# Layer-two token loads issued from ScalarE's queue, in steps five to eight of the preceding run

## The chip, the cores and the metric
One core of one Trainium2 chip. The metric is the device time of one execution in microseconds; a kernel is judged by the median of its runs. The core has five engines that run their own instruction streams and meet at semaphores: TensorE (matmul), VectorE, ScalarE, GpSimd and SyncE. TensorE's clock can be granted at 2.4 or 1.2 GHz. DMAs are issued from an engine's instruction stream and are carried out by 16 DMA engines.

## The reference
Channel attention over 6016 tokens of 256 channels, then two feed-forward layers of width 2048. All data are float32.

```python
qn = q / (norm(q, axis=1) + 1e-06);  kn = k / (norm(k, axis=1) + 1e-06)
a = softmax(kn.T @ qn / tau)                      # 256 x 256
x = v @ a                                         # 6016 x 256
h = x @ w_in;   g = s * relu(h)**2 + b;           x = g @ w_out       # layer one
h = x @ w2_in;  g = max(h, 0) + alpha * min(h, 0);  out = g @ w2_out  # layer two
```

## The kernel before
After the attention matrix is folded into layer one's input weights, the kernel walks over the tokens in 12 runs: runs 0 to 5 are layer one, runs 6 to 11 layer two. A run takes a pair of token tiles of 512 columns (448 in runs 5 and 11). Every float32 operand is split in a high part (`x_hi`, `ws_hi`, ...) and a low part (`x_lo`, ...), and each product is three matmul passes: high by high, low by high, high by low (L428 to L430).

A run has 8 steps (`STEPS`), each for two blocks of 128 hidden channels. The first product of a step is done in the Strassen-Winograd way, with 7 products instead of 8 (`PROD`): their token operands are the 7 sums in `x_hi[run % 2]` and `x_lo[run % 2]`, in the order `X_ORDER`. TensorE's order in a step is A11, A12, project C11, S2, S1, project C22, S3, project C21, project C12, A22, S4, where a `project` multiplies a gated block of the step before with the output weights (6 matmuls) and each other one is 3 matmuls: 45 matmuls a step. The engines around it:

- ScalarE copies partial products out of PSUM (`s1` after A11, `u2` after S2, `u3` after S3), makes the high part of each gated block (`g_high`), and ends each step with `c21`, which waits for A22 (`m4_done`) and for VectorE to be through with the old block (`g_split`). In layer one `c21` is a relu and, after a wait for it, a square; in layer two it is one copy.
- VectorE adds the pieces (`sum_of`), applies the gate and makes the low parts (`g_low`). S4 waits for its sum for C22.
- In steps 4 to 8 counted from run 5's start, the weights are exchanged for those of layer two: SyncE loads four pieces of a block (`load_w2`, L330), GpSimd merges them (L397 to L400), ScalarE makes the high part (`ws_high`, L611) and VectorE the low part (`ws_low`, L810); likewise for the output weights (L322, L625, L821). Two temporaries are in turn used for `load_w2`, so that block 10's load waits for `ws_low` of block 8.

Layer one's result is turned back into the 7 sums and stored to DRAM at the beginning of the next run (`store_x2`, L308); layer two's runs load it again (L316): 14 DMAs of 256 KB a run (224 KB for run 11), high and low part of each sum. There are two buffers, so that the loads for run r + 1 can go once run r - 1 is through (`m3_done`) and its tokens are stored (`x2_stored`). The first product of a layer-two run waits for all 14 (L437):

```python
if j == 0 and layer(run) == 1 and s == A11:
    pe.wait_ge(x_loaded[run % 2], 16 * 2 * PROD * ((run - PAIRS) // 2 + 1))
```

All of these DMAs are issued by SyncE, in the order in which its code has them: in run 5 `store_x2(4)`, `load_x(6)`, then the weight loads; in run 6 `store_x2(5)`, `load_x(7)`; from run 7 on `load_x(run + 1)` and then the output stores of the run before.

Of the kernel before, what the change touches and what calls it, by code (L numbers as in the profile page):

```python
# [21 lines left out]
PAIRS = 6  # L22
LAST_TILE = (N - (PAIRS - 1) * 2 * TILE) // 2
STEPS = NF // 2
PROD = 7
RUNS = 2 * PAIRS
# [6 lines left out]
X_ORDER = (0, 4, 6, 1, 3, 2, 5)  # L33
# [30 lines left out]
def width(run):  # L64
    return LAST_TILE if run % PAIRS == PAIRS - 1 else TILE
# [6 lines left out]
def wait(eng, sem, count):  # L72
    if count > 0:
        eng.wait_ge(sem, count)


def build(nc, q, k, v, tau, moe_w_in, moe_w_out, moe_s, moe_b, moe2_w_in, moe2_w_out, moe2_alpha, out):
    q_rows = q[0].rearrange("(p r) c -> p r c", p=P)
    k_rows = k[0].rearrange("(p r) c -> p r c", p=P)
    x2_dram = nc.dram_tensor("x2_dram", (PAIRS, PROD, 2, P, TILE), F32, kind="Internal").ap()  # L80
# [11 lines left out]
    with ExitStack() as ctx:  # L92
        def sem(name):
            return ctx.enter_context(nc.semaphore(name))
# [5 lines left out]
        def at(name, offset, shape, dt):  # L100
            return nc.alloc_sbuf_tensor_at(name, [P] + shape, dt, offset=arena + offset)
# [5 lines left out]
        x_hi = [at(f"x_hi{i}", 88 * K + 28 * K * i, [PROD, TILE], F32R) for i in range(2)]  # L107
        x_lo = [at(f"x_lo{i}", 102 * K + 28 * K * i, [PROD, TILE], F32R) for i in range(2)]
# [75 lines left out]
        x_loaded = [sem(f"x_loaded{i}") for i in range(2)]  # L184
# [41 lines left out]
        x2_stored = sem("x2_stored")  # L226
# [6 lines left out]
        m3_done = sem("m3_done")  # L233
# [16 lines left out]
        def f32(ap):  # L250
            return ap.bitcast(F32)

        def layer(run):
            return run // PAIRS
# [31 lines left out]
        @block.sync  # L286
        def _(sp):
            def load_chunk(i):
                slot, r = i % RAW, ROWS_OF[i]
                wait(sp, squares_done, i - RAW + 1)  # L290
                wait(sp, qk_used, i - RAW + 1)
                for a, rows in enumerate((q_rows, k_rows)):
                    sp.dma_start(qk_raw[:, slot, a, 0:r, :], rows[:, ROW_AT[i]:ROW_AT[i] + r, :])\
                        .then_inc(qk_loaded[slot], 16)

            def load_v(pair, t):
                wait(sp, v_turned, 2 * CB * pair + CB * t)
                js = width(pair) // SQ
                src = v_squares(pair, t)
                for g in range(G):  # L300
                    sp.dma_start(v_raw[g * SQ:(g + 1) * SQ, 0:js * CB, :], src[g]).then_inc(v_loaded, 16)  # L301

            def store_x2(run):
                w = width(run)
                for i, s in enumerate(X_ORDER):
                    sp.wait_ge(out_split, PROD * run + i + 1)
                    for part, x in enumerate((x_hi, x_lo)):
                        sp.dma_start(x2_dram[run, s, part, :, 0:w], f32(x[run % 2][:, s, 0:w])).then_inc(x2_stored, 16)  # L308

            def load_x(run):  # L310
                w = width(run)
                sp.wait_ge(x2_stored, 16 * 2 * PROD * min(run - 1, PAIRS))
                sp.wait_ge(m3_done, STEPS * (run - 1))
                for s in X_ORDER:
                    for part, x in enumerate((x_hi, x_lo)):
                        sp.dma_start(f32(x[run % 2][:, s, 0:w]), x2_dram[run - PAIRS, s, part, :, 0:w]).then_inc(x_loaded[run % 2], 16)  # L316

            def load_wo(i):
                wait(sp, wo_split, i - 1)
                if i >= 2:  # L320
                    sp.wait_ge(wsum_added, 2 * min(i - 1, STEPS))
                sp.dma_start(wo_raw[:, i % 2, :, :], wo_rows[i // STEPS][i % STEPS]).then_inc(wo_loaded[i % 2], 16)  # L322

            def load_w2(j):
                if j == 0:
                    sp.wait_ge(v_turned, 2 * CB * PAIRS)
                if j >= 2:
                    sp.wait_ge(ws_split, STEPS + j - 1)
                for b, h, slot in ((0, 0, A11), (0, 1, S4), (1, 0, A12), (1, 1, A22)):
                    sp.dma_start(w2_tmp[j % 2][:, slot, :], w2_blocks[b, h, j]).then_inc(w2_loaded[j % 2], 16)  # L330

            def store_y(run, n):
                t, b = y_order(run)[n]
                sp.wait_ge(y_turned, 4 * (run - PAIRS) + n + 1)
                dst = out_squares(run - PAIRS, t)
                for g in range(G):
                    sp.dma_start(dst[b, g], by_squares(y_sq[g * SQ:(g + 1) * SQ, CB * t + b, 0:width(run)]))\
                        .then_inc(y_stored, 16)

            for i in range(CHUNKS):  # L340
                load_chunk(i)
            load_v(0, 0)
            for b in range(CB):
                sp.dma_start(stage[:, b, :], moe_w_in[b * P:(b + 1) * P, :]).then_inc(win_loaded[b], 16)
            load_wo(0)
            load_wo(1)
            load_v(0, 1)
            for run in range(PAIRS):
                if run + 1 < PAIRS:
                    load_v(run + 1, 0)  # L350
                if run == 0:
                    for i in range(2, STEPS):
                        load_wo(i)
                if run == PAIRS - 1:
                    for i in range(2):
                        load_wo(STEPS + i)
                        load_w2(i)
                if run > 0:
                    store_x2(run - 1)
                if run + 1 < PAIRS:  # L360
                    load_v(run + 1, 1)
            load_x(PAIRS)
            for i in (2, 4):
                load_w2(i)
                load_w2(i + 1)
                load_wo(STEPS + i)
                load_wo(STEPS + i + 1)
            load_w2(6)
            load_w2(7)
            load_wo(STEPS + 6)  # L370
            load_wo(STEPS + 7)
            store_x2(PAIRS - 1)
            load_x(PAIRS + 1)
            for run in range(PAIRS + 1, RUNS):
                if run + 1 < RUNS:
                    load_x(run + 1)
                for n in range(4):
                    store_y(run - 1, n)
            for n in range(4):
                store_y(RUNS - 1, n)  # L380
            sp.wait_ge(y_stored, 16 * G * 4 * PAIRS)
# [185 lines left out]
        def _(sc):  # L567
# [69 lines left out]
            def c21(run, j):  # L637
                n, w = run * STEPS + j, width(run)
                if layer(run) == 1:
                    copy(run, j, m4_done, g_split[C21], cb[:, C21, :], 1, c21_read)  # L640
                    return
                c = cb[:, C21, 0:w]
                sc.wait_ge(m4_done, n + 1)
                wait(sc, g_split[C21], n)
                sc.activation(c, h_a[n % 2][:, 0:w], ACT.Relu).then_inc(c21_read, 1)
                sc.wait_ge(c21_read, n + 1)
                sc.activation(c, c, ACT.Square).then_inc(g_done[C21], 1)
# [7 lines left out]
            def take_out(run, t, b):  # L655
# [9 lines left out]
                else:  # L665
# [2 lines left out]
                    wait(sc, y_turned, 4 * (run - PAIRS))  # L668
                    sc.activation(y_raw[:, CB * t + b, 0:w], acc[t][:, b, 0:w], ACT.Copy).then_inc(y_act, 1)

            def splits(run, j, part):
                if 0 < run <= PAIRS:
                    for i in OUT_HI.get(j, ((), ()))[part]:
                        out_high(run - 1, i)
                if run + 1 < PAIRS:
                    for i in NEXT_HI.get(j, ((), ()))[part]:
                        x_high(run + 1, i)

            def step(run, j):
                n = run * STEPS + j  # L680
                copy(run, j, m1_done, sum_done[C11], s1, 0, s1_done)
                if n > 0:
                    g_high(n - 1, C21)
                    g_high(n - 1, C12)
                g_high(n, C11)
                copy(run, j, m6_done, sum_done[C12], u2, 0, u2_done)
                for i in ws_at(n):
                    ws_high(i)
                for i in wo_at(n):
                    wo_high(i)  # L690
                splits(run, j, 0)
                copy(run, j, m7_done, sum_done[C22], u3, 1, u3_done)
                splits(run, j, 1)
                if j == 0 and run > 0:
                    for b in range(CB):
                        take_out(run - 1, 0, b)
                g_high(n, C22)
                if j == 0 and run > 0:
                    take_out(run - 1, 1, 0)
                c21(run, j)  # L700

            sc.wait_ge(consts_ready, 1)
            sc.activation(unused[:, 0:1], ones[:, 0:1], ACT.Sqrt)
            for i in range(CHUNKS):
                slot, part, r = i % RAW, i % 2, ROWS_OF[i]
# [328 lines left out]
```

## Time and profile before

| what | value |
|---|---|
| median of 3 runs | 1071.3 us (1070.34 to 1072.33) |
| the profiled execution | 1070.1 us, span 1068.3 us |
| TensorE matmuls | 1032.1 us busy (97%), x4579 |
| VectorE | 856.6 us (80%) |
| ScalarE | 607.5 us (57%) |
| GpSimd | 40.9 us (4%) |
| mean granted TensorE clock | 0.985 |
| DMA | 77.04 MB, mean 72 GB/s |

The span runs from the first to the last instruction of one profiled execution; its rows are times from the span's start. In the rows PE is TensorE's matmuls, PEld its weight loads, DVE VectorE, ACT ScalarE, POOL GpSimd and SPq SyncE's issuing of DMAs. L316 is line 316 of the kernel. The seven runs from 5 on begin near 483.6, 566.7, 650.8, 732.4, 814.0, 895.6 and 977.2 us.

### The profile page before, as it was taken

The numbers are of one execution on the slowest core, as the hardware profiler recorded it, in microseconds if no ns is written. First come the engines' busy times: TensorE is split into PE (matmuls) and PEld (weight loads), VectorE is DVE, ScalarE is ACT, GpSimd is POOL, SyncE is SP. The second block draws the span as 40 slices with busy tenths as digits, with TensorE's granted clock in tenths as the row PEclk, the third lists the DMA queues.
The fourth block names the chain that finished last, engine by engine and source line by source line (L and its number), as shares of the span: only waits on it lengthen the run. The fifth ranks groups of instructions, "written<-read, shape, count | busy, mean of one in ns | idle before, by whom it ended". The sixth has DMA issues, their size and how long they took to land.

```text
span 1068.3 us, 13360 instructions
## 1 busy us (share of the span) xinstructions
PE 1032.1 (97%) x4579; PEld 862.8 (81%) x4579; DVE 856.6 (80%) x1308; ACT 607.5 (57%) x1014; POOL 40.9 (4%) x61
## 2 busy tenths in 40 slices
PE   8879999999999999999979999999999999999995
PEld 6757888888888888888967788888888888888994
DVE  5888998888788798798879978778777777877874
ACT  5565666566567567566656545445445455455452
POOL 1101100000000000020041000000000000000000
PEclk9988999999999999999989999999999999999998
DMA  9721111310410410510740434104104103100201
GB/s 352 236 43 30 40 21 45 114 20 22 137 20 3 156 18 1 164 31 1 264 122 10 146 114 148 30 1 148 30 1 148 31 1 127 34 1 2 38 1 34
DMA packets 136228, 77.04 MB, mean 72 GB/s; under 512 B 102608, under 2 KB 114912, under 8 KB 135904
## 3 DMA queue, kind: packets, MB, share of 16 engines
q1 hardware_dynamic: 136032, 76.18, 23.9%
q8 instruction: 36, 0.59, 0.2%
q14 instruction: 32, 0.26, 0.1%
q0 software_dynamic: 128, 0.01, 0.0%
HBM read 48.44 MB, written 27.72 MB: 71 GB/s over the span
## 4 chain that ended last, share of the span: by engine, by line
PE 88%; DVE 4%; DMA 2%; SPq 2%; issue 1%; ACT 1%; POOL 0%; DVEq 0%; ACTq 0%
PE acc L428 15%; PE acc L430 15%; PE acc L429 15%; PE hab L428 8%; PE hab L429 8%; PE hab L430 8%; PE hcd L428 6%; PE hcd L430 6%; PE hcd L429 6%; PE acc L500 2%; SPq L301 1%; DMA stage<-in_moe_w_in_dram 1%; DMA qk_raw<-in_k_dram 1%; SPq L316 1%; DVE cb L836 1%
## 5 line engine op out<-in xcount | busy, mean ns | idle before, releaser
L653 ACT ACTIVATE g_hi<-cb 128x512 fp32r<-128x512 f32 (+1 forms) x384 | 233.6, 620 | 237.6 <-DVE cb L851 132.6
L428 PE MATMUL acc<-g_hi,wo_hi 128*128 128x512 f32 (+1 forms) x768 | 296.5, 386 | 0.3 <-DVE g_lo L857 0.3
L429 PE MATMUL acc<-g_lo,wo_hi 128*128 128x512 f32 (+1 forms) x768 | 296.2, 386 | 0.0
L430 PE MATMUL acc<-g_hi,wo_lo 128*128 128x512 f32 (+1 forms) x768 | 296.1, 386 | 0.0
L857 DVE TENSOR_TENSOR g_lo<-cb,g_hi 128x512 fp32r<-128x512 f32 (+1 forms) x384 | 245.3, 679 | 54.0 <-ACT g_hi L653 53.1
L428 PEld LDWEIGHTS acc<-g_hi,wo_hi 128*128 128x128 f32 x768 | 144.4, 188 | 27.6 <-DVE g_lo L857 0.6
L429 PEld LDWEIGHTS acc<-g_lo,wo_hi 128*128 128x128 f32 x768 | 144.5, 188 | 27.1
L430 PEld LDWEIGHTS acc<-g_hi,wo_lo 128*128 128x128 f32 x768 | 144.4, 188 | 27.1
L428 PE MATMUL hab<-x_hi,ws_hi 128*128 128x512 f32 (+1 forms) x384 | 149.5, 389 | 11.3 <-ACT u L635 10.5
L851 DVE SCALAR_TENSOR_TENSOR cb<-cb,alph 128x512 f32<-128x512 f32 (+1 forms) x192 | 142.1, 740 | 20.3 <-ACT cb L635 14.2
L429 PE MATMUL hab<-x_lo,ws_hi 128*128 128x512 f32 (+1 forms) x384 | 148.6, 387 | 0.0
L430 PE MATMUL hab<-x_hi,ws_lo 128*128 128x512 f32 (+1 forms) x384 | 148.3, 386 | 0.0
L428 PE MATMUL hcd<-x_hi,ws_hi 128*128 128x512 f32 (+1 forms) x288 | 112.3, 390 | 1.8 <-DVE cb L836 1.3
L839 DVE SCALAR_TENSOR_TENSOR cb<-hcd,sign,u 128x512 f32<-128x512 f32 (+1 forms) x96 | 70.4, 734 | 53.4 <-issue 53.4
L429 PE MATMUL hcd<-x_lo,ws_hi 128*128 128x512 f32 (+1 forms) x288 | 111.6, 388 | 0.0
L430 PE MATMUL hcd<-x_hi,ws_lo 128*128 128x512 f32 (+1 forms) x288 | 111.6, 387 | 0.0
L847 DVE SCALAR_TENSOR_TENSOR cb<-cb 128x512 f32<-128x512 f32 (+1 forms) x144 | 98.8, 686 | 4.9
L428 PEld LDWEIGHTS hab<-x_hi,ws_hi 128*128 128x128 f32 x384 | 72.4, 189 | 28.5 <-ACT u L635 13.1
L635 ACT ACTIVATE u<-hab,sign 128x512 f32<-128x512 f32 (+1 forms) x96 | 64.6, 673 | 51.4 <-PE hab L430 51.4
L836 DVE TENSOR_TENSOR cb<-hcd,u 128x512 f32<-128x512 f32 (+1 forms) x96 | 64.9, 676 | 31.1 <-issue 18.6
L635 ACT ACTIVATE u<-hab 128x512 f32<-128x512 f32 (+1 forms) x96 | 56.2, 586 | 50.0 <-PE hab L430 50.0
L430 PEld LDWEIGHTS hab<-x_hi,ws_lo 128*128 128x128 f32 x384 | 72.5, 189 | 13.5
(121 smaller groups left out, 950.0 us busy)
## 6 DMA issues: line engine op xcount, KB each, us to landing
x_dram<-x_hi SPq DMA_DIRECT2D x35, 256.0 KB, 2.6
x_dram<-x_lo SPq DMA_DIRECT2D x35, 256.0 KB, 2.8
x_hi<-x_dram SPq DMA_DIRECT2D x35, 256.0 KB, 4.8
x_lo<-x_dram SPq DMA_DIRECT2D x35, 256.0 KB, 5.1
qk_raw<-in_q_dram SPq DMA_DIRECT2D x10, 512.0 KB, 10.3
qk_raw<-in_k_dram SPq DMA_DIRECT2D x10, 512.0 KB, 11.5
v_raw<-in_v_dram SPq DMA_DIRECT2D x40, 128.0 KB, 3.3
out_dram<-y_sq SPq DMA_DIRECT2D x80, 64.0 KB, 2.2
```

The lines of the kernel that those rows point to most:

```text
L301: sp.dma_start(v_raw[g * SQ:(g + 1) * SQ, 0:js * CB, :], src[g]).then_inc(v_loaded, 16)
L428: pe.matmul(dst, w_hi, m_hi, start=start, stop=False, skip_group_check=True)
L429: pe.matmul(dst, w_hi, m_lo, start=False, stop=False, skip_group_check=True)
L430: return pe.matmul(dst, w_lo, m_hi, start=False, stop=stop, skip_group_check=True)
L500: mm = pe.matmul(s_acc[:, b, 0:C], qk_raw[:, i % RAW, 1, r, b * P:(b + 1) * P], qk_raw[:, i % RAW, 0, r, :], start=(i == 0 and r == 0), st ...
L635: sc.activation(dst[:, 0:w], h_a[n % 2][:, 0:w], ACT.Copy, scale=scale).then_inc(done, 1)
L653: sc.activation(g_hi[:, blk, 0:w], cb[:, blk, 0:w], ACT.Copy).then_inc(g_hi_done[blk], 1)
L836: ve.tensor_tensor(out_, bank[:, 0:w], part[:, 0:w], ALU.add).then_inc(sum_done[blk], 1)
L839: ve.scalar_tensor_tensor(out=out_, in0=bank[:, 0:w], scalar=sign[:, f:f + 1], in1=part[:, 0:w], op0=ALU.mult, op1=ALU.add).then_inc(sum_d ...
L847: ve.scalar_tensor_tensor(out=c, in0=c, scalar=0.0, in1=c, op0=ALU.max, op1=ALU.mult)\
L851: ve.scalar_tensor_tensor(out=c, in0=c, scalar=alph[:, f:f + 1], in1=c, op0=ALU.mult, op1=ALU.max)\
L857: ve.tensor_tensor(g_lo[:, blk, 0:w], cb[:, blk, 0:w], f32(g_hi[:, blk, 0:w]), ALU.subtract)\
```

## The change
The function `load_x` and its calls leave SyncE's stream. ScalarE gets it instead, one load at a time: four loads behind `c21` in steps of index 4, 5 and 6, two in the step of index 7, in each of runs 5 to 10, for the run that follows. The first of the 14 has the same two waits as before. Nothing else is changed.

```diff
-            def load_x(run):
-                w = width(run)
-                sp.wait_ge(x2_stored, 16 * 2 * PROD * min(run - 1, PAIRS))
-                sp.wait_ge(m3_done, STEPS * (run - 1))
-                for s in X_ORDER:
-                    for part, x in enumerate((x_hi, x_lo)):
-                        sp.dma_start(f32(x[run % 2][:, s, 0:w]), x2_dram[run - PAIRS, s, part, :, 0:w]).then_inc(x_loaded[run % 2], 16)
...
                 if run + 1 < PAIRS:
                     load_v(run + 1, 1)
-            load_x(PAIRS)
             for i in (2, 4):
                 load_w2(i)
                 load_w2(i + 1)
...
             store_x2(PAIRS - 1)
-            load_x(PAIRS + 1)
             for run in range(PAIRS + 1, RUNS):
-                if run + 1 < RUNS:
-                    load_x(run + 1)
                 for n in range(4):
                     store_y(run - 1, n)
...
+            loads = [(s, x, part) for s in X_ORDER for part, x in enumerate((x_hi, x_lo))]
+            loads_at = {4: loads[0:4], 5: loads[4:8], 6: loads[8:12], 7: loads[12:14]}
+
+            def load_x(run, s, x, part):
+                w = width(run)
+                if (s, part) == (X_ORDER[0], 0):
+                    sc.wait_ge(x2_stored, 16 * 2 * PROD * min(run - 1, PAIRS))
+                    sc.wait_ge(m3_done, STEPS * (run - 1))
+                sc.dma_start(f32(x[run % 2][:, s, 0:w]), x2_dram[run - PAIRS, s, part, :, 0:w])\
+                    .then_inc(x_loaded[run % 2], 16)
...
                 c21(run, j)
+                if PAIRS <= run + 1 < RUNS:
+                    for s, x, part in loads_at.get(j, ()):
+                        load_x(run + 1, s, x, part)
```

## Rows read from the trace of the kernel before

**Rows 1.** The page's first part: busy us, share of the span, instructions.
```profile
PE 1032.1 (97%) x4579; PEld 862.8 (81%) x4579; DVE 856.6 (80%) x1308; ACT 607.5 (57%) x1014; POOL 40.9 (4%) x61
```

**Rows 2.** Windows, run 7: length, busy us (instructions) per engine, TensorE clock, DMA share, GB/s.
```profile
650.80:732.40 81.60, 81.60 (x361) 67.57 (x361) 62.92 (x92) 41.93 (x68) 0.00 (x0) 1.00 0.20 59
```

**Rows 3.** Who waited for whom, whole span: us in total, times, longest us.
```profile
ACT ws_hi L611 <- POOL w_tmp L400: 5.9, 2, 4.2
PE hab L428 <- ACT u L635: 10.5, 5, 6.4
```

**Rows 4.** Timeline of SyncE's issues, run 5: start us, duration us, what.
```profile
523.59 0.32 SPq L316 DMA_DIRECT2D x_hi<-x_dram  x1
...
530.31 3.82 SPq L330 DMA_DIRECT2D w_tmp<-in_moe_w_in_dram  x8
```

**Rows 5.** Timeline of GpSimd, run 5; in brackets idle before and its releaser.
```profile
537.21 0.46 POOL L397 TENSOR_TENSOR w_tmp<-w_tmp 128x128 f32<-128x128 f32 x1 [68.98 <-DMA w_tmp<-in_moe_w_in_dram]
```

**Rows 6.** Timeline of ScalarE, run 5, steps 4 and 5.
```profile
531.31 0.58 ACT L647 ACTIVATE cb<-cb 128x448 f32<-128x448 f32 x1
531.79 0.53 ACT L635 ACTIVATE s<-hab 128x448 f32<-128x448 f32 x1
...
534.41 0.53 ACT L635 ACTIVATE u<-hab 128x448 f32<-128x448 f32 x1
```

**Rows 7.** Timeline of VectorE, run 5, steps 4 and 5.
```profile
525.36 2.09 DVE L810 TENSOR_TENSOR ws_lo<-w_tmp,ws_hi 128x896 fp32r<-128x896 f32 x2 [0.33 <-ACT ws_hi L611]
...
532.62 0.62 DVE L836 TENSOR_TENSOR cb<-hcd,s 128x448 f32<-128x448 f32 x1
```

**Rows 8.** Timeline of TensorE, run 5: first matmul of S4 in steps 4 and 5.
```profile
529.63 0.47 PE L428 MATMUL hcd<-x_hi,ws_hi 128*128 128x448 f32 x1 [0.25 <-DVE cb L836]
...
546.25 0.74 PE L428 MATMUL hcd<-x_hi,ws_hi 128*128 128x448 f32 x1
```

**Rows 9.** Timeline of TensorE, run 8, step 0: first matmul of A11, of S2.
```profile
732.23 0.39 PE L428 MATMUL hab<-x_hi,ws_hi 128*128 128x512 f32 x1
...
734.95 0.39 PE L428 MATMUL hab<-x_hi,ws_hi 128*128 128x512 f32 x1
```

**Rows 10.** Timeline of ScalarE, end of run 7 and start of run 8.
```profile
730.69 0.63 ACT L653 ACTIVATE g_hi<-cb 128x512 fp32r<-128x512 f32 x1 [1.66 <-DVE cb L851]
731.75 0.69 ACT L635 ACTIVATE cb<-hab,sign 128x512 f32<-128x512 f32 x1 [0.42 <-PE hab L430]
...
736.69 0.68 ACT L635 ACTIVATE u<-hab,sign 128x512 f32<-128x512 f32 x1
```

**Rows 11.** Timeline of VectorE, run 8, step 0: the sum for C11.
```profile
734.59 0.75 DVE L839 SCALAR_TENSOR_TENSOR cb<-hcd,sign,s 128x512 f32<-128x512 f32 x1
```

**Rows 12.** Line 316: ns min/median/max; landing of first pair at 732.4, then 895.6 us.
```profile
L316 SPq DMA_DIRECT2D x_hi<-x_dram x42: 319/432/1564, 523.6 to 902.4; - x42
...
DMA to landing us min/median/max: 2.7/2.8/3.0
...
DMA to landing us min/median/max: 2.5/2.6/2.7
```

**Rows 13.** Timelines of ScalarE and TensorE where run 6 begins.
```profile
567.71 0.58 ACT L647 ACTIVATE cb<-cb 128x448 f32<-128x448 f32 x1
566.74 0.40 PE L428 MATMUL hab<-x_hi,ws_hi 128*128 128x512 f32 x1
```

**Rows 14.** TensorE after idle time: two windows (PEclk is third from the end), three timeline rows.
```profile
80.60:87.00 6.40, 5.81 (x14) 4.55 (x15) 4.87 (x8) 3.38 (x6) 1.80 (x2) 0.50 0.17 41
545.00:548.00 3.00, 3.00 (x8) 2.23 (x9) 2.32 (x5) 0.97 (x2) 2.81 (x6) 0.50 0.61 165
...
79.17 0.50 PE L428 MATMUL hab<-x_hi,ws_hi 128*128 128x512 f32 x1 [1.72 <-ACT u L635]
81.19 0.79 PE L428 MATMUL hcd<-x_hi,ws_hi 128*128 128x512 f32 x1 [1.05 <-DVE cb L836]
...
582.83 0.50 PE L428 MATMUL hab<-x_hi,ws_hi 128*128 128x512 f32 x1 [0.77 <-ACT u L635]
```

## The prediction
> **What bounds the kernel now.** The page's busy shares come first: TensorE's matmuls are busy for 97% of the span [rows 1]. A windows view by run then shows how firmly. From 650.80 to 732.40 us, which is run 7, the matmul engine is busy in all 81.60 us at full clock, 360 matmuls at 0.227 us (the row counts one at the edge), while VectorE works for 62.9 us and ScalarE for 41.9 [rows 2]. Runs 8 to 10 have the same row. So in layer two every microsecond that TensorE stands is a microsecond of the total, and nothing but TensorE standing costs anything. The third view is who waited for whom: TensorE waited 10.5 us for ScalarE's copy into `u`, 6.4 us of it at once, and ScalarE itself waited 5.9 us for GpSimd's merge of the layer-two weights [rows 3]. That single hole is in run 5, and the change touches its cause.
>
> **The hole in run 5.** SyncE's timeline shows why GpSimd was late. The first token load of layer two is issued at 523.59 and the first weight piece behind the 14 loads at 530.31 [rows 4]; GpSimd starts its merge at 537.21 [rows 5], and ScalarE, which starts the copy into `u` at 534.41 [rows 6], has to wait 5.9 us for two blocks behind it [rows 3]. Without the loads in front, SyncE would wait for the split of weight block 8 only (`load_w2(2)` waits for that), which VectorE ends near 526.4 [rows 7]; eight pieces at 0.48 each are out by 530.3, and the first block's merge could be over near 532.5, the second's near 534.5, both before ScalarE asks. So the 5.9 us of waiting go, and with them the rest of the half-clock time that followed: TensorE ran at half clock until about 548, and the 1.75 us after the step's last product at 546.25 [rows 8] lose half, 0.9 us. Gain 6.8 us. What is late next is the ordinary chain of these steps: the last product of step 4 already waits 0.25 us for VectorE's sum [rows 8], behind ScalarE's splits.
>
> **ScalarE's queue in run 5.** Four issues now stand behind `c21` in steps 4, 5 and 6. I take SyncE's durations: 0.32 for the first, 0.43 for the others and 0.05 between them, 1.8 us for four (14 take 6.7 us) [rows 4, 12]. In layer one `c21` ends with the square, which starts at 531.31; I let the issues start 0.05 later, while the square runs. They end at 533.1, so the copy into `s` that started at 531.79 [rows 6] starts 1.3 us later, and its sum on VectorE, at 532.62 [rows 7], 1.1 us later. TensorE has no slack in these steps, so I charge 1.1 us in each of steps 5, 6 and 7: 3.3 us. Run 5 nets -3.5 us; its bounds are -6.8 (issues hidden) and +1.5 (issues twice as long).
>
> **ScalarE's queue in layer two.** In run 7's last step `c21` starts at 731.75 [rows 10]. Four issues behind it would run from 731.80 to 733.6; the copy into `s` then ends at 734.3 (0.69 each), and its sum on VectorE, which is in the middle of a chain of its own, starts at 734.59 anyway [rows 11]; S2 on TensorE starts at 734.95 [rows 9]. The next margin is thinner: `u` starts at 736.69, is through at 737.37, and S3 starts twelve matmuls behind S2, at 737.67 [rows 9, 10], but `u` hangs on the gate on VectorE, which isn't moved. So 15 steps at zero; the other bound is 0.5 us each (issues half as long again), +7.5 us.
>
> **The last two loads of each run.** This is the expensive part. Before, all 14 were issued at the start of the preceding run, 80 us ahead. Now the last two are issued after `c21` of step 7, and `c21` is nearly the last thing of a run: its input is done when only S4 (three matmuls) is left before the next run's first product, which needs all 14 loads. The first product starts at 732.23 [rows 9], 0.48 us after `c21` starts. A pair of loads issued onto idle DMA engines lands 2.7 and 3.0 us after its issues, the second issue 0.37 us after the first [rows 12]. So 731.80 + 0.37 + 3.0 = 735.17, and TensorE stands 2.94 us. That holds for the four boundaries from 6/7 to 9/10: 11.8 us. The narrower loads for run 11 land in 2.7 us [rows 12]: 2.64 us. At 5/6 `c21` is late and has its square, started at 567.71, against a first product at 566.74 [rows 13]: 567.76 + 3.37 - 566.74 = 4.39 us. Together 18.8 us of standing that nothing can hide, since TensorE executes in order and had no slack to give back. The Trainium skill's page "DMA: Bandwidth & Descriptors", section "Anatomy of one DMA", gives a transfer 2.0 us plus its bytes over 436 GB/s (measured on another issuing path); for 256 KB that is an estimate of 2.6 us, which would make the sum some 2.4 us smaller. The trace's 3.0 decides.
>
> **The clock.** TensorE's granted clock has fallen after standing. After 1.72 and 1.05 us of idle with three matmuls between them it was 0.50 (1.2 GHz instead of 2.4) for 6.4 us, half of which is lost, 3.2 us; after the 6.4 us hole TensorE worked 3.0 us at 0.50, a loss of 1.5 us; a single hole of 0.77 us was followed by no slower matmul [rows 14]. A hole of 2.9 to 4.4 us lies between. I take 1.5 us at each of six boundaries, by the row of the single hole; the bounds are 0 and 3.2. That is 9.0 us (0 to 19.2).
>
> **What SyncE does with the free time.** Output stores now go ahead of where the loads stood. Nobody waited for them in the trace, and the stores of run 5's tokens, which ScalarE's first wait in run 6 needs, are issued in steps 2 and 3, before it. Nothing.
>
> **The sum.** -3.5 + 18.8 + 9.0 + 0 = +24.3 us. The profiled execution took 1070.1 us (span 1068.3 and 1.8 around it), so 1094.4; the median of the runs shown is 1.2 higher, and on it the forecast is 1095.6, said as 1096.
>
> **Rivals.**
> A, the forecast: DMA issues keep their place in ScalarE's order and start when `c21` starts. 1096 us; 1087 to 1112 with the bounds of clock and issue time put to it (clock 0: 1086.6; clock 3.2 each: 1105.8, and up to 7.5 more if the issues disturb layer two). Chance 0.65.
>
> B, the issues start earlier than `c21`: they go as soon as the instruction ahead of it has started, at 730.69 [rows 10], since `c21` may sit waiting for its product without holding the issue back. Then each boundary is 1.06 us shorter: 1.88 four times, 1.58 and 3.3 give 12.4; holes this short cost less clock, 0.5 each, 3.0; run 5's issues are nearly hidden, -6. Together +9.4, 1081 us. For it: nothing in the code makes a load wait for `c21`. Against: the wait for `g_split[C21]` stands between the two. Chance 0.18. The Trainium skill, "Perfetto Trace Analysis", section "Sequencer Loop", says that engine instructions are pushed into a queue and wait there, while control instructions start in the sequencer; read literally that is this rival, and no row here has a DMA issued from ScalarE to test it.
>
> C, an issue holds ScalarE twice as long as SyncE (0.87 instead of 0.43). Four then end at 735.2, the sum for C11 and S2 are late by 1.1 us in each of 15 steps (17 us), the boundaries grow by 0.45 each (2.7) and run 5 by 5: +49, 1120 us. For it: SyncE's own issues stretch to 1.56 us once. Against: the median of 42 is 0.43. Chance 0.10.
>
> D, the other side: the issues run so far ahead that the last pair is out by 732.23 - 3.37 = 728.86 us. Then no boundary stalls, and what remains is run 5's gain: -6.5, 1065 us. It decides at that instant, 1.8 us before the instruction that precedes `c21` has started [rows 10]; for that ScalarE would have to pass two of its own waits. Chance 0.05. The remaining 0.02 is gain and loss cancelling.
>
> **How the numbers follow.** A change below about 0.2% (2.1 us) can't be told from none here. A, B and C are all slower: 0.93. D is faster: 0.05. Same: 0.02. The range 1080 to 1112 holds A nearly whole and most of B; C and D are left out.
>
> **What would show it.** Right: in the waits of TensorE, `hab` at L428 waits for a DMA into `x_hi` or `x_lo` six times, some 19 us in all, longest at 5/6; granted clock 0.5 after them; no 6.4 us wait for `u`; GpSimd's third merge near 531 instead of 537; the copy into `s` in steps 5 to 7 starts right behind the fourth issue; run 7's 81.6 us becomes 84.5 to 88. The pair's issue time against `c21`'s start separates A from B, the issue durations separate A from C. Wrong: runs 7 to 10 still at 81.6 us (D), or steps 5 to 7 of each layer-two run longer than 10.2 us (C). The weakest term is the clock.

## The result and the profile after

| | before | after |
|---|---|---|
| median | 1071.2 us (1070.3 to 1072.3, 4 runs) | 1093.1 us (1090.4 to 1093.9, 4 runs) |
| the profiled execution | 1070.1 us, span 1068.3 | 1090.4 us, span 1088.6 |

The ratio is 1.020 (95% interval 1.018 to 1.022): 22 us slower. The profiled execution of after is the fastest of its four, so its own difference, 20.3 us, is a little under that of the medians.

The first view is who waited for whom on TensorE, from 150 us on: us in total, times, longest. The 6.4 us wait for `u` of [rows 3] is gone. In its place stands the DMA of `x_lo`, five times, and one wait of 4.1 us which the trace can't name.

```profile
PE hab L416 <- DMA x_lo<-x_dram: 13.7, 5, 2.8
PE hab L416 <- issue: 4.4, 2, 4.1
```

TensorE's timeline gives the first matmul of runs 6 to 11; the figure in brackets is the idle time before it, and the line answers to the first of [rows 9] and the second of [rows 13].

```profile
567.40 0.76 PE L416 MATMUL hab<-x_hi,ws_hi 128*128 128x512 f32 x1 [4.07 <-issue]
656.27 0.47 PE L416 MATMUL hab<-x_hi,ws_hi 128*128 128x512 f32 x1 [2.85 <-DMA x_lo<-x_dram]
740.93 0.77 PE L416 MATMUL hab<-x_hi,ws_hi 128*128 128x512 f32 x1 [2.78 <-DMA x_lo<-x_dram]
826.88 0.47 PE L416 MATMUL hab<-x_hi,ws_hi 128*128 128x512 f32 x1 [2.74 <-DMA x_lo<-x_dram]
911.53 0.77 PE L416 MATMUL hab<-x_hi,ws_hi 128*128 128x512 f32 x1 [2.79 <-DMA x_lo<-x_dram]
997.29 0.44 PE L416 MATMUL hab<-x_hi,ws_hi 128*128 128x448 f32 x1 [2.54 <-DMA x_lo<-x_dram]
```

Read the differences of the starts against the 81.6 us of [rows 2]. Runs 7 and 9, at full clock, take 84.66 and 84.65 us, 3.05 more: one hole (a hole is idle time of TensorE). Runs 8 and 10 take 85.95 and 85.76. The durations say why: 0.77 where the others have 0.47, since these two begin at half clock, and so does run 6. A window right behind the hole at 740.93 (the eighth column is the granted clock) shows 0.50, 1.2 GHz:

```profile
741.50:743.70 2.20, 2.20 (x7) 1.72 (x6) 0.00 (x0) 1.11 (x3) 0.00 (x0) 0.50 0.00 0
```

ScalarE's timeline at the end of run 7 answers to [rows 10]. The first of the two loads starts in the same hundredth of a microsecond as `c21`.

```profile
736.46 0.64 ACT L641 ACTIVATE g_hi<-cb 128x512 fp32r<-128x512 f32 x1 [1.66 <-DVE cb L854]
737.51 0.69 ACT L623 ACTIVATE cb<-hab,sign 128x512 f32<-128x512 f32 x1 [0.41 <-PE hab L418]
737.51 0.33 ACTq L668 DMA_DIRECT2D x_hi<-x_dram  x1
737.88 0.45 ACTq L668 DMA_DIRECT2D x_lo<-x_dram  x1
742.59 0.69 ACT L623 ACTIVATE s<-hab,sign 128x512 f32<-128x512 f32 x1 [4.39 <-PE hab L418]
```

The line's own figures (issue durations in ns, then the landings of this pair) answer to [rows 12]: the median issue is 0.02 us longer than SyncE's, and the pair lands within 0.1 us of SyncE's pair.

```profile
L668 ACTq DMA_DIRECT2D x_lo<-x_dram x42: 450/453/610, 531.4 to 994.5; - x42
...
DMA to landing us min/median/max: 2.6/2.8/2.9
```

In run 5 SyncE's first weight piece goes out at 526.11 instead of 530.31 [rows 4], GpSimd starts its merge at 529.56 instead of 537.21 [rows 5], and ScalarE's issues stand where the copy into `s` did [rows 6]: that copy now waits 1.37 us for them.

```profile
526.11 3.66 SPq L322 DMA_DIRECT2D w_tmp<-in_moe_w_in_dram  x8
```
```profile
529.56 0.63 POOL L385 TENSOR_TENSOR w_tmp<-w_tmp 128x128 f32<-128x128 f32 x1 [61.70 <-DMA w_tmp<-in_moe_w_in_dram]
```
```profile
532.34 0.45 ACTq L668 DMA_DIRECT2D x_lo<-x_dram  x1
532.89 0.54 ACT L623 ACTIVATE s<-hab 128x448 f32<-128x448 f32 x1 [1.37 <-issue]
```

### The profile page after: what moved, and what is told of

It is laid out like the page before. It is cut to its first block, busy times and chain, and to the rows that moved or that the text cites. A ratio compares the mean times of both kernels' runs of the same rounds, so it can differ in the third digit from the quotient of the medians.

```text
span 1088.6 us, 13360 instructions
## 1 busy us (share of the span) xinstructions
PE 1037.8 (95%) x4579; PEld 863.9 (79%) x4579; DVE 856.8 (79%) x1308; ACT 605.8 (56%) x1014; POOL 40.2 (4%) x61
## 4 chain that ended last, share of the span: by engine, by line
PE 86%; DVE 5%; DMA 3%; issue 2%; ACT 2%; SPq 1%; ACTq 0%; DVEq 0%
PE acc L416 15%; PE acc L418 15%; PE acc L417 15%; PE hab L416 8%; PE hab L418 7%; PE hab L417 7%; PE hcd L416 6%; PE hcd L418 5%; PE hcd L417 5%; PE acc L488 2%; DMA x_lo<-x_dram 1%; DVE ws_lo L813 1%; SPq L301 1%; DMA qk_raw<-in_k_dram 1%; DMA stage<-in_moe_w_in_dram 1%
## 5 line engine op out<-in xcount | busy, mean ns | idle before, releaser
L416 PE MATMUL hab<-x_hi,ws_hi 128*128 128x512 f32 (+1 forms) x384 | 151.0, 393 | 24.9 <-DMA x_lo<-x_dram 13.7
```

Of the source, the lines that this page charges most:

```text
L416: pe.matmul(dst, w_hi, m_hi, start=start, stop=False, skip_group_check=True)
```

## The experiments

The times below are medians beside the kernel before on the same chip (1071.0, 1071.3 and 1071.7 us in three sessions). The theory is the prediction's: the pair that is issued last lands late for the first product, which makes six holes and, behind them, time at half clock; in run 5 weights come earlier, less what ScalarE's issues cost. "Run 5" below is measured from ScalarE's first copy into `s` of run 5 to that of run 6: before 83.8 us. It comes from one profiled execution of each kernel, and the medians gain more than it shows, by 0.5 to 2.6 us in the seven kernels below that are faster than the one before. The profiled execution of the kernel before is itself 1.1 us under its median, which may be part of that; the rest isn't placed. So a difference of 1 us between two single traces settles nothing.

**The pair ahead of c21.** In step 7, the two loads go ahead of `c21` instead of behind it:

```diff
+                if j == 7 and PAIRS <= run + 1 < RUNS:
+                    for s, x, part in loads_at[j]:
+                        load_x(run + 1, s, x, part)
                 c21(run, j)
-                if PAIRS <= run + 1 < RUNS:
+                if j < 7 and PAIRS <= run + 1 < RUNS:
```

> The changed kernel with the last two loads of a run issued ahead of c21 of step 7, behind the high part of the block C22, about 1.05 us earlier. Theory (the hole at a boundary is the pair's issue time plus 0.37 plus its landing, counted against the first product, and nothing else): each of the six holes is 1.05 us shorter, 12.4 us of standing left instead of 18.7, and fewer or no falls of the clock: 1080 to 1083 us against 1093. Rival (the first product waits for all the DMA engines to drain, or for the loads of step 6 too): holes shorten by less than 0.5 us each, over 1089 us.

Measured: 1080.4 us, ratio 1.009 (1.0075 to 1.0104). The pair's first issue starts with the instruction ahead of `c21`, 1.04 us before it, and TensorE's waits shrink by about as much each, 13.7 to 8.1 us over the five (the longest, at 5/6, by 0.7 only, 4.1 to 3.4):

```profile
734.27 0.63 ACT L641 ACTIVATE g_hi<-cb 128x512 fp32r<-128x512 f32 x1 [1.66 <-DVE cb L857]
734.27 0.33 ACTq L668 DMA_DIRECT2D x_hi<-x_dram  x1
734.63 0.45 ACTq L668 DMA_DIRECT2D x_lo<-x_dram  x1
735.31 0.69 ACT L623 ACTIVATE cb<-hab,sign 128x512 f32<-128x512 f32 x1 [0.42 <-PE hab L418]
```
```profile
PE hab L416 <- DMA x_lo<-x_dram: 8.1, 5, 1.8
PE hab L416 <- issue: 3.4, 1, 3.4
```

Of the 12.7 us gained, some 6.3 are the shorter holes. The rest is of the size of the clock term; in this trace the clock fell only behind the longest hole, at 5/6. The rival is out.

**The pair behind u3.** The same two loads go behind the copy into `u3` of step 7, 3.4 us ahead of `c21`:

```diff
                 copy(run, j, m7_done, sum_done[C22], u3, 1, u3_done)
+                if j == 7 and PAIRS <= run + 1 < RUNS:
+                    for s, x, part in loads_at[j]:
+                        load_x(run + 1, s, x, part)
```

> The changed kernel with the last two loads of a run issued behind the copy into u3 of step 7, some 3.4 us ahead of c21. Theory: the pair lands at 731.75 on the before's time scale, the first product starts at 732.23, so all six holes and their clock falls go, and only run 5 is left: 6.8 us from SyncE's queue less 3.3 us from four issues a step on ScalarE's, 3.5 us less than before, 1067.7 us. Rival (issuing on ScalarE costs TensorE time in layer two's steps 5 to 7 as well): 15 steps at 0.2 to 0.5 us, 1070.7 to 1075 us, with runs 7 to 10 over 82.5 us.

Measured: 1066.2 us, ratio 0.996 (0.9946 to 0.9974). All six holes are gone, run 5 takes 80.5 us, and runs 7, 8 and 9 take 81.60 us to the hundredth, as the first copies of runs 8 and 9 show for run 8. So the twelve issues behind `c21` in steps of index 4 to 6 cost layer two nothing, and the position of two loads of 14 was worth 27 us. The time is 1.5 us under what I gave.

```profile
728.74 0.69 ACT L623 ACTIVATE s<-hab,sign 128x512 f32<-128x512 f32 x1 [0.67 <-PE hab L418]
810.34 0.69 ACT L623 ACTIVATE s<-hab,sign 128x512 f32<-128x512 f32 x1 [0.67 <-PE hab L418]
```

What the issues cost run 5 stands in this kernel's waits of TensorE: three for the copy into `s`. The kernel without loads and the one with SyncE's three portions, both below, have none of these.

```profile
PE hab L416 <- ACT s L623: 2.6, 3, 0.9
```

**The holes filled.** The changed kernel with extra matmuls ahead of the first product's wait, whose result that product overwrites:

```diff
+                if j == 0 and layer(run) == 1:
+                    w = width(run - 1)
+                    for i in range(FILL):    # FILL = 12
+                        pe.matmul(a[:, 0:w], ws_hi[:, STEPS - 1, i % PROD, :], x_hi[(run - 1) % 2][:, i % PROD, 0:w],
+                                  start=True, stop=True, skip_group_check=True)
                 product(run, j, A11, a, True, False).then_inc(m1_done, 1)
```

> The changed kernel with 12 more matmuls (512 or 448 columns) at the start of runs 6 to 11, ahead of the first product's wait, on the old run's tokens, into the bank which that product then opens anew; they fill 2.5 to 2.7 us of each hole. Theory (what lies beyond the standing itself is the half-clock time after it): the first product still starts when its tokens land, but the clock doesn't fall, so about 1087 us, some 4 to 6 us under the changed kernel. Rival (the clock term is nothing and the rest of the 22 us is elsewhere): 1092 to 1094 us, the same as the changed kernel.

Measured: 1086.0 us, ratio 1.0144 (1.0127 to 1.0161), 7 us under the changed kernel although the tokens land no sooner. TensorE's timeline at 7/8: the 12 matmuls, and the first product right behind at its usual 0.50, not 0.77.

```profile
736.38 2.88 PE L467 MATMUL hab<-x_hi,ws_hi 128*128 128x512 f32 x12
739.25 0.50 PE L417 MATMUL hab<-x_hi,ws_hi 128*128 128x512 f32 x1
```

From 88 us to the end of run 11 the granted clock never falls in this trace, and run 7 is as long as with open holes (84.60 us against 84.66). The theory holds; the gain, 7.1 us, is just over the 4 to 6 that I gave.

**Twice the issues.** The kernel with its pair behind `u3`, each load of runs 7 to 11 cut in two:

```diff
+                for lo, hi in ((0, w),) if run == PAIRS else ((0, w // 2), (w // 2, w)):
+                    sc.dma_start(f32(x[run % 2][:, s, lo:hi]), x2_dram[run - PAIRS, s, part, :, lo:hi])\
+                        .then_inc(x_loaded[run % 2], 16)
```

> The kernel with the last pair behind u3, and each load of runs 7 to 11 cut into two of half the columns: eight issues behind c21 in steps 5 to 7 as ScalarE counts them (indices 4 to 6), four behind u3. Theory (an issue holds ScalarE for its 0.45 us; four fitted into ScalarE's spare time in layer two exactly, with 0.3 us left at u3 and at the sum for C11): eight take 3.8 us, the copy into s ends 1.4 us after S2 wants it, 15 steps at 1.2 to 1.7 us, 18 to 26 us more than with four, 1085 to 1092 us. Rival (ScalarE's sequencer issues beside its engine and the zero of layer two has nothing to do with a margin): within 2 us of 1066 us.

Measured: 1093.7 us, ratio 1.020 (1.0187 to 1.0216), 27 us over the same kernel with four and so just over the 18 to 26 that I gave. An issue of half the columns takes as long (0.45), eight hold ScalarE from 701.53 to 705.34, and TensorE waits for `s` in exactly 15 steps:

```profile
701.47 0.69 ACT L623 ACTIVATE cb<-hab,sign 128x512 f32<-128x512 f32 x1 [0.42 <-PE hab L418]
701.53 0.81 ACTq L669 DMA_DIRECT2D x_hi<-x_dram  x2
...
704.30 0.94 ACTq L669 DMA_DIRECT2D x_lo<-x_dram  x2
705.34 0.69 ACT L623 ACTIVATE s<-hab,sign 128x512 f32<-128x512 f32 x1 [3.18 <-issue]
```
```profile
PE hab L416 <- ACT s L623: 18.7, 15, 1.5
```

Run 8 takes 86.6 us instead of 81.6: 1.7 us in each of the three steps with issues, of which the wait is 1.25. The zero of layer two was a margin: four issues fit, eight don't.

**SyncE, weights first.** The kernel before, with `load_x(PAIRS)` moved in SyncE's code from ahead of the loop `for i in (2, 4)` to the end of its first pass:

```diff
-            load_x(PAIRS)
             for i in (2, 4):
...
                 load_wo(STEPS + i + 1)
+                if i == 2:
+                    load_x(PAIRS)
```

> The kernel before, all loads still issued by SyncE, but run 6's 14 loads stand behind the first group of layer-two weight loads (blocks 10 and 11) instead of ahead of it. Theory (the hole in run 5 comes from the order of SyncE's queue alone): the 6.4 us wait and its half-clock time go, 6.8 us less than before, 1064.4 us, and runs 7 to 10 stay at 81.6 us. Rival (the gain of run 5 in the changed kernel needs the loads off SyncE's queue, because weight block 12 or the tokens would be late otherwise): less than 3 us gained, a wait of TensorE for x_lo or of ScalarE for GpSimd appears later in run 5 or at its end.

Measured: 1067.0 us, ratio 0.9965 (0.9953 to 0.9977): 4.0 us gained, not 6.8; run 5 in the trace is at 82.4 us, only 1.4 less. My expectation missed and its rival's was half right: a 4.0 us wait for `u` opened one step later, though the gain by the median is over its 3 us. The next weights, issued right behind the tokens at 537.99, reach GpSimd at 545.52:

```profile
537.99 3.91 SPq L330 DMA_DIRECT2D w_tmp<-in_moe_w_in_dram  x8
```
```profile
545.52 0.46 POOL L398 TENSOR_TENSOR w_tmp<-w_tmp 128x128 f32<-128x128 f32 x1 [11.14 <-DMA w_tmp<-in_moe_w_in_dram]
```

That is 7.5 us from issue to merge, against 3.45 in the changed kernel, where no tokens were in flight: the pieces land 5.3 us after their issue in the middle case here, 2.1 there.

**SyncE, behind the second group.** The same line ahead of `load_w2(6)` instead:

> The kernel before with run 6's 14 loads one group later still: on SyncE's queue behind weight blocks 10 to 13, ahead of blocks 14 and 15, where SyncE waits some 7 us for a split anyway. With the loads behind the first group a hole of 4.4 us had opened in step 6, with weight block 12 late. Theory (only the place in SyncE's order matters, and ScalarE's issues cost run 5 3.3 us): no hole is left, run 5 takes 77.3 us from copy to copy instead of 83.8, and the whole 1064.5 us, 1.5 us or more under the changed kernel with its pair behind u3. Rival (the layer-two weights can't come in time with all these loads on SyncE's queue, wherever they stand): a hole of 2 us or more in step 7 or at the first product of run 6, 1066 us or more.

Measured: 1068.7 us, ratio 0.9968 (0.9956 to 0.9981). My expectation missed in the same way, and its rival's forecast came true: weights issued at 549.30 (landing 5.3 us later), merged at 557.01, a 2.4 us hole in step 7, run 5 at 81.6 us. In both kernels the 14 token loads, 3.7 MB in one piece, delayed the small loads right behind them.

**All behind u3.** The changed kernel with the loads of all four steps behind the copy into `u3`, none behind `c21`:

> The changed kernel with all loads of steps of index 4 to 7 issued behind the copy into u3, where ScalarE stands 2.1 us in run 5 and 1.7 us in layer two for VectorE's gate, none behind c21. Theory (an issue costs only where ScalarE has work waiting behind it): run 5 loses the 3.3 us that four issues behind c21 cost, 77.3 us, no holes at the boundaries, 1063 to 1064.5 us. Rival (run 5 in the changed kernels is slower than 77.3 us for another reason, DMA traffic beside the weight loads): run 5 stays at 80.5 us, 1066 us.

Measured: 1068.8 us, ratio 0.9977 (0.9967 to 0.9987); run 5 at 83.0 us. Both forecasts missed, though the rival named the right cause, traffic beside the weight loads. ScalarE's timeline in step 4 shows it, and with it issues that run ahead, which the prediction has only in its rival B. The row of TensorE below it is the last matmul of S3, the product that `u3` copies:

```profile
525.24 0.49 ACT L613 ACTIVATE wo_hi<-wo_raw,sign 128x256 fp32r<-128x256 f32 x1
525.61 0.37 ACTq L668 DMA_DIRECT2D x_hi<-x_dram  x1
525.64 0.50 ACT L613 ACTIVATE wo_hi<-wo_raw,sign 128x256 fp32r<-128x256 f32 x1
526.01 0.47 ACTq L668 DMA_DIRECT2D x_lo<-x_dram  x1
526.04 0.90 ACT L613 ACTIVATE wo_hi<-wo_raw,sign 128x256 fp32r<-128x256 f32 x2
526.52 0.46 ACTq L668 DMA_DIRECT2D x_hi<-x_dram  x1
526.84 0.53 ACT L623 ACTIVATE u<-hab 128x448 f32<-128x448 f32 x1
```
```profile
525.15 0.36 PE L418 MATMUL hab<-x_hi,ws_lo 128*128 128x448 f32 x1
```

The loads stand behind all five of these instructions in the program, and the first is issued at 525.61, ahead of four of them, and 0.10 us after the end of S3 at 525.51, for which the last of the five had to wait. They cost ScalarE nothing there. But their megabyte now meets the weight pieces that SyncE issues at the same time, which land 3.9 us after their issue in the middle case instead of 2.1; GpSimd's merge starts at 531.69 instead of 529.56, and ScalarE waits for it:

```profile
537.65 0.95 ACT L599 ACTIVATE ws_hi<-w_tmp 128x896 fp32r<-128x896 f32 x1 [2.46 <-POOL w_tmp L388]
```

**No loads in run 5.** The kernel before without `load_x(PAIRS)`, run 6 working on what its buffers hold:

> The kernel before without the token loads for run 6 (that run multiplies what its buffers held before; its part of the output is wrong and nothing else changes): the floor for run 5. Theory: 77.3 us from copy to copy, 6.5 under before, 1064.5 us, the same within 0.7 us as the loads in three portions. Rival (even without token loads the weights come late once the chain moves up): a hole stays, run 5 over 79 us.

**Tiny loads.** The kernel with its pair behind `u3`, `w = 8 if run == PAIRS else width(run)` in `load_x`:

> The changed kernel with its last pair behind u3, the loads for run 6 cut to 8 of 512 columns: the same 14 issues by ScalarE in run 5 with 1/64 of the traffic (run 6 multiplies old data otherwise). Theory (behind c21 an issue costs run 5 by ScalarE's time): run 5 stays at 80.5 us, 3.2 above the kernel without loads. Rival (the 3.2 us are DMA traffic beside the weight loads): run 5 at 77.3 us, like the kernel without loads.

Measured, in one session: without loads 1064.3 us, ratio 0.9935 (0.9918 to 0.9951); with ScalarE's 14 issues and 1/64 of the traffic 1067.0 us, ratio 0.9956 (0.9941 to 0.9972). ScalarE's first copies of runs 5 and 6, without loads and then with tiny ones:

```profile
482.53 0.55 ACT L634 ACTIVATE s<-hab 128x448 f32<-128x448 f32 x1
560.39 0.67 ACT L634 ACTIVATE s<-hab,sign 128x512 f32<-128x512 f32 x1
```
```profile
484.76 0.55 ACT L623 ACTIVATE s<-hab 128x448 f32<-128x448 f32 x1
565.14 0.67 ACT L623 ACTIVATE s<-hab,sign 128x512 f32<-128x512 f32 x1
```

77.9 and 80.4 us, both as the theories had it (77.3 and 80.5). With full loads it was 80.5: spread by fours behind `c21`, the issuing costs 2.5 us (2.7 between the medians; the three waits for `s` were 2.6) and the traffic next to nothing.

**SyncE, in three portions.** The kernel before with `load_x` taking a part of `X_ORDER`:

```diff
-            load_x(PAIRS)
+            load_x(PAIRS, X_ORDER[0:1])
             for i in (2, 4):
...
                 load_wo(STEPS + i + 1)
+                load_x(PAIRS, X_ORDER[1:4] if i == 2 else X_ORDER[4:7])
```

> The kernel before with run 6's 14 loads on SyncE's queue in three portions: two ahead of the first group of layer-two weight loads, six behind it, six behind the second, each into a stretch where SyncE waits for a split. Placed in one piece behind the first or the second group they had only moved the hole (4.4 us in step 6, 2.8 us in step 7), the weight pieces landing 7 us after their issue behind 3.7 MB of tokens. Theory (what makes the hole is 14 loads in one piece ahead of small weight loads on the same DMA engines, on whichever queue): no hole over 1.1 us, run 5 at 77 to 78 us from copy to copy instead of 83.8, whole 1064 to 1065 us. Rival (SyncE's queue can't carry both in time; the loads must leave it): a hole of 2 us or more again, 1066 us or more.

Measured: 1064.9 us, ratio 0.9934 (0.9918 to 0.995), run 5 at 78.2 us, 0.3 over the floor; the theory held. This kernel beats both the one before (by 6.8 us) and the changed one, and all its loads are SyncE's. SyncE's rows show the gap: the second portion's last load goes out at 531.82, and the next weights only at 535.49; they land 2.0 us after their issue.

```profile
531.82 0.43 SPq L317 DMA_DIRECT2D x_lo<-x_dram  x1
535.49 3.87 SPq L331 DMA_DIRECT2D w_tmp<-in_moe_w_in_dram  x8
```

## Why the prediction was right, step by step

It said 1096 us, with 1080 to 1112; 1093.1 was measured, by the mechanism of its rival A. Two slips in its working change nothing: A's bounds add up to 1113 and not 1112, and the sum by the page's figure would be 2.2 us smaller and not 2.4. Its terms, against the runs:

- **The last two loads.** Six holes, forecast at 18.8 us. Measured from the start of the last matmul before each hole to that of the first behind it, less one matmul's 0.20 or 0.23 us, they are 4.23, 3.01, 2.94, 2.90, 2.94 and 2.70: 18.7. Moving the pair by 1.04 us shortened them by 0.7 to 1.2 each, moving it by 3.4 us removed them, and with them all of the loss. This is shown.
- **Rival A against B.** `c21` and the first issue start together, not 1.05 us apart. B's mechanism exists all the same: with all loads behind `u3`, issues went ahead of four instructions. The two cases fit one reading: an issue waits until the semaphores of the instructions ahead of it are met, and not until these have run. `c21` ran as soon as its product was there, so its issue started with it; the copy into `u3` had its product at 525.51, the issue went at 525.61, and the copy itself, behind four others on the engine, ran at 526.84. In step 6 of that run it is the same, 550.48 and 550.53. The Trainium skill, "Perfetto Trace Analysis", section "DVE / Act Engine Instruction", has one queue for instructions that wait for a semaphore and another for those that wait for the engine. The traces agree if an issue passes the second and not the first; they don't show the queues themselves. What B had wrong is that a wait for a product holds nothing back.
- **Rival C.** An issue took ScalarE 0.45 us, SyncE 0.43. C fell with that.
- **The clock.** The weakest term, 9.0 us. In the profiled execution run 8 lost 1.3, run 10 1.4 (85.76 less 81.6 and less its shorter hole) and run 6 1.9 (88.9 us from first product to first product against 83.9 before, less its hole): 4.6. So the size of one loss, 1.5, was right, and the count was not: three of the five holes of 2.5 to 2.9 us of idle were not followed by a fall. The medians of the changed kernel and of the one with filled holes differ by 7.1 us, and that is the term as the median sees it. It was too large by 2 to 4.4 us, and is nearly the whole miss. Which holes are followed by a fall stays open; that a guess of six falls came near the median is in part luck.
- **Run 5.** The net was forecast at -3.5 us. In the traces it is -3.3 (83.8 to 80.5), by the medians -4.8. The issues cost 2.5 to 2.7, not 3.3: TensorE waited at most 0.9 us in each of the three steps, not 1.1. The hole was worth 5.9 us by the traces (83.8 to 77.9, the floor) and 7.3 by the medians, so whether 6.8 was too large isn't shown.
- **The terms together.** From the traces -3.3, 18.7 and 4.6 make 20.0 us, against 20.3 between the two profiled executions.
- **Layer two.** Zero, and 81.60 us measured; the margin was real, as eight issues showed.
- **What I had wrong about run 5's hole.** The prediction put it down to SyncE's order alone: weights issued at 530.31 where 526.4 was possible. The order is part of it, but two kernels with the tokens behind the weights kept a hole. The other part is that a weight piece lands late behind 3.7 MB of tokens in flight. The change took both away at once, since it also spread the loads by fours; three portions on SyncE do as well. So ScalarE's queue wasn't needed for that gain. Of the 7.65 us by which GpSimd's merge was late before (537.21 against 529.56), 4.2 are the later issue (530.31 against 526.11) and 3.45 the slower landing (6.9 us from issue to merge against 3.45). How much of TensorE's gain each part has was not taken apart.

## What to carry to other kernels

When an issue is moved onto a compute engine's queue, look up for the last of the transfers what the instruction ahead of it waits for, and how long before the consumer that is: here two of 14 loads behind the last instruction of a loop body cost all of the loss. A wait on TensorE costs its length and here, at the median, more than a third of that again in clock (7.1 on 18.7), so filling the holes with throwaway matmuls paid 7 us although the holes stayed. And before loads leave a queue, try them on the same queue in portions, each ahead of a stretch in which the queue has nothing to issue: that gave the fastest kernel here.

## What the runs showed of the hardware

- A DMA issue on ScalarE is not strictly in the order of execution: it went 1.23 us ahead of an instruction that precedes it in the program (525.61 against 526.84) and held nothing up there. It did not go ahead of a semaphore: it came 0.10 us after the product that this instruction waited for (525.51), and with `c21` in the same hundredth of a microsecond (737.51).
- An issue's time on ScalarE hardly depends on the bytes: 0.45 us for 128 rows of 2 KB and about 0.45 of 1 KB.
- After holes of 2.5 to 2.9 us TensorE's clock fell in some cases and not in others within one execution; after 1.4 to 1.8 us of idle it didn't in the kernel with the pair ahead of `c21`.
- Small loads (64 KB, eight of them) issued behind 14 loads of 256 KB were merged 6.9 to 7.7 us after their first issue in three kernels, 3.45 with no tokens in flight.
